# Rank products of two routers in fp32r, and a counter row spread over the partitions

### What is the reference?

```python
x = attention(r, k, v, w, u)              # 3072 x 384
idx = argmax(normed(x) @ normed(emb).T / tau, axis=1)
x[idx == e] = gate * (relu(x[idx == e] @ w1[e]) @ w2[e])        # layer 1
idx = argmax(x @ w_gate, axis=1)
out[idx == e] = gate * eom * (relu(x[idx == e] @ w1b[e]) @ w2b[e])   # layer 2
```

### Which lines change?

The one-hots and the counts of both routers, and copies of the triangle and of the ones, become fp32r, so that the rank products take fp32r operands. In the first router VectorE now sums one-hots and counts into a fp32 tile `placed` and copies that into the fp32r count row in a separate operation, behind a semaphore. In the second router the base of the slots, which stood as `CAP * e` in partition 0 alone, is spread over the partitions as `CAP / 128 * e` (25 e) in each. GpSimd makes the two copies of the constants at the start.

```diff
--- before.py
+++ after.py
@@ -84,6 +84,8 @@
         ident = sb("ident", [P, P])
         ones = sb("ones", [P, P])
         before = sb("before", [P, P])
+        ones_r = sb("ones_r", [P, P], F32R)
+        before_r = sb("before_r", [P, P], F32R)
         iota8 = sb("iota8", [P, E])
         iota_mult = sb("iota_mult", [P, TILES])
         iota_g = sb("iota_g", [P, TT])
@@ -110,7 +112,8 @@
         tau = sb("tau", [P, 2])
         r4 = sb("r4", [P, 10, B])
         z4 = sb("z4", [P, 3, B, E])
-        oh5 = sb("oh5", [P, 2, B + 1, E])
+        oh5 = sb("oh5", [P, 2, B + 1, E], F32R)
+        placed = sb("placed", [P, E])
         accbase = sb("accbase", [P, E])
         sum8 = sb("sum8", [P, E])
         slot4 = sb("slot4", [P, 2, B], I32)
@@ -122,6 +125,7 @@
 
         r1 = sb("r1", [P, 12])
         r8 = sb("r8", [P, 8, E])
+        oha = sb("oha", [P, 2, E], F32R)
         slot2 = sb("slot2", [P, 1], I32)
 
 
@@ -207,7 +211,7 @@
             return {n: sem(prefix + n) for n in names.split()}
 
         landed = [[sem(f"landed{q}_{b}") for b in range(B)] for q in range(2)]
-        rts = [sems("rt0_", "lt_ps lt lg lgc root shifted ex oh cnt rread step slots"),
+        rts = [sems("rt0_", "lt_ps lt lg lgc root shifted ex oh cnt rread base step slots"),
                sems("rt1_", "yt_ps yt_sb row lg shifted sel ex oh cnt slots step")]
         padaddr = [sem(f"padaddr{m}") for m in range(2)]
         tabs = [sem(f"tabs{m}") for m in range(2)]
@@ -353,6 +357,8 @@
             link(gp.memset(ones[:, :], 1.0))
             link(gp.affine_select(out=before[:, :], in_=ones[:, :], compare_op=ALU.is_gt, fill=0.0, base=0,
                                   pattern=[[1, P]], channel_multiplier=-1))
+            link(gp.tensor_copy(ones_r[:, :], ones[:, :]))
+            link(gp.tensor_copy(before_r[:, :], before[:, :]))
             link(gp.iota(iota8[:, :], [[1, E]], base=-E, channel_multiplier=0, allow_small_or_imprecise_dtypes=True))
             link(gp.iota(iota_mult[:, :], [[P, TILES]], base=0, channel_multiplier=0, allow_small_or_imprecise_dtypes=True))
             link(gp.iota(iota_g[:, :], [[1, TT]], base=0, channel_multiplier=0, allow_small_or_imprecise_dtypes=True))
@@ -807,14 +813,16 @@
                 v.wait_ge(rt["cnt"], n + 1)
                 if n % NCHUNK == NCHUNK - 1:
                     v.reduce_sum(sum8[:, :], TOTALS.rearrange("p (b e) -> p e b", e=E), AXX)
-                v.tensor_tensor(z4[:, 2], RANKS.rearrange("p (b e) -> p b e", e=E), oh5[:, n % 2, 1:], ALU.mult)\
+                v.tensor_tensor(z4[:, 2], RANKS.rearrange("p (b e) -> p b e", e=E), oh5[:, n % 2, 1:].bitcast(F32), ALU.mult)\
                  .then_inc(rt["rread"], 1)
-                v.reduce_sum(oh5[:, 1 - n % 2, 0], oh5[:, n % 2].rearrange("p b e -> p e b"), AXX)
+                v.reduce_sum(placed[:, :], oh5[:, n % 2].bitcast(F32).rearrange("p b e -> p e b"), AXX).then_inc(rt["base"], 1)
                 v.wait_ge(rt["rread"], n + 1)
                 if n % NCHUNK == NCHUNK - 1:
                     v.tensor_copy(padi[:, 0, :], sum8[:, :]).then_inc(padaddr[0], 1)
                 step1(n, 12, v.reduce_sum(at, z4[:, 2], AXX))
                 v.tensor_copy(slot4[:, q], at).then_inc(rt["slots"], 1)
+                v.wait_ge(rt["base"], n + 1)
+                v.tensor_copy(oh5[:, 1 - n % 2, 0], placed[:, :])
 
             def split_lo(e, slot, q):
 
@@ -924,7 +932,7 @@
             with v.Else():
                 v.nop()
 
-            ohr, acc, ohi = (r8[:, j, :] for j in range(3))
+            ohr, acc, ohi = oha[:, 0, :].bitcast(F32), oha[:, 1, :].bitcast(F32), r8[:, 2, :]
             logit = r8[:, 4:6, :].rearrange("p a e -> p (a e)")
             NSTEP = 8
             mx, nmx, t2, t10, gsel, se, ex, sec, slotf, ytok = (r1[:, j:j + 1] for j in range(10))
@@ -942,7 +950,7 @@
                 step(1, v.tensor_reduce(mx, logit[:, 0:E], AXX, ALU.max))
                 step(2, v.scalar_tensor_tensor(out=ohi, in0=logit[:, 0:E], scalar=mx, in1=iota8[:, :], op0=ALU.is_equal, op1=ALU.mult))
                 step(3, v.tensor_reduce(t2, ohi, AXX, ALU.min))
-                v.tensor_scalar(ohr, iota8[:, :], t2, t10, ALU.subtract, ALU.is_equal).then_inc(r2["oh"], 1)
+                v.tensor_scalar(oha[:, 0, :], iota8[:, :], t2, t10, ALU.subtract, ALU.is_equal).then_inc(r2["oh"], 1)
                 v.tensor_scalar(nmx, mx, -1.0, None, ALU.mult).then_inc(r2["shifted"], 1)
                 v.wait_ge(r2["oh"], g)
                 v.scalar_tensor_tensor(out=r8[:, 6], in0=logit[:, E:2 * E], scalar=1.0, in1=ohr, op0=ALU.mult, op1=ALU.mult,
@@ -959,7 +967,7 @@
                 v.wait_ge(r2["row"], g)
                 v.tensor_scalar(slot2[:, :], slotf, t10, None, ALU.add)
                 v.tensor_copy(yrow[:, TOK:TOK + 1], ytok)
-                step(5, v.tensor_tensor(acc, acc, ohr, ALU.add))
+                step(5, v.tensor_tensor(oha[:, 1, :], acc, ohr, ALU.add))
                 v.wait_ge(r2["ex"], g)
                 step(6, v.tensor_scalar(ex, ex, 1.0, None, ALU.add))
                 step(7, v.tensor_scalar(sec, se, 1e-9, ex, ALU.add, ALU.mult))
@@ -971,8 +979,7 @@
             link(v.memset(yrow[:, :], 0.0))
             link(v.memset(ytok, PAD))
             link(v.memset(t10, PAD))
-            link(v.memset(acc, 0.0))
-            link(v.tensor_copy(acc[0:1], ecap[0:1, :]))
+            link(v.tensor_copy(oha[:, 1, :], accbase[:, :]))
             v.sem_inc(r2["slots"], 1)
 
             for m in range(2):
@@ -1115,11 +1122,11 @@
             def ranks1(n):
                 pe.wait_ge(r1s["oh"], n + 1)
                 OH = oh5[:, n % 2].rearrange("p b e -> p (b e)")
-                pe.matmul(RANKS, before[:, :], OH[:, E:], start=True, stop=False, skip_group_check=True)
+                pe.matmul(RANKS, before_r[:, :], OH[:, E:], start=True, stop=False, skip_group_check=True)
                 for d in range(B):
-                    last = pe.matmul(RANKS[:, d * E:], ones[:, :], OH[:, 0:(B - d) * E], start=False, stop=(d == B - 1), skip_group_check=True)
+                    last = pe.matmul(RANKS[:, d * E:], ones_r[:, :], OH[:, 0:(B - d) * E], start=False, stop=(d == B - 1), skip_group_check=True)
                 if n % NCHUNK == NCHUNK - 1:
-                    last = pe.matmul(TOTALS, ones[:, :], OH, start=True, stop=True, skip_group_check=True)
+                    last = pe.matmul(TOTALS, ones_r[:, :], OH, start=True, stop=True, skip_group_check=True)
                 last.then_inc(r1s["cnt"], 1)
 
             def step(c, u, b, nu, nb):
@@ -1205,7 +1212,7 @@
                 pe.nop()
 
             r2 = rts[1]
-            ohr, acc = r8[:, 0, :], r8[:, 1, :]
+            ohr, acc = oha[:, 0, :], oha[:, 1, :]
 
             def transpose_y(g):
                 pe.wait_ge(moes[0]["y_sb"], g)
@@ -1222,11 +1229,11 @@
 
             def ranks_y(g, totals=False):
                 pe.wait_ge(r2["oh"], g)
-                pe.matmul(bank[3][:, 32:32 + E], before[:, :], ohr, start=True, stop=False)
-                last = pe.matmul(bank[3][:, 32:32 + E], ones[:, :], acc, start=False, stop=True)
+                pe.matmul(bank[3][:, 32:32 + E], before_r[:, :], ohr, start=True, stop=False)
+                last = pe.matmul(bank[3][:, 32:32 + E], ones_r[:, :], acc, start=False, stop=True)
                 if totals:
-                    pe.matmul(bank[3][:, 48:48 + E], ones[:, :], ohr, start=True, stop=False)
-                    last = pe.matmul(bank[3][:, 48:48 + E], ones[:, :], acc, start=False, stop=True)
+                    pe.matmul(bank[3][:, 48:48 + E], ones_r[:, :], ohr, start=True, stop=False)
+                    last = pe.matmul(bank[3][:, 48:48 + E], ones_r[:, :], acc, start=False, stop=True)
                 last.then_inc(r2["cnt"], 1)
 
             for m in range(2):
```

### Where does the old version spend its time?

One profiled execution on the slowest core, in us unless ns is written; L12 is line 12 of the kernel. 1 busy time (PEld: TensorE's weight loads), 2 busy tenths in 40 slices (PEclk: granted clock), 3 DMA queues, 4 the chain that ended last, 5 costly groups with the idle time before them and its releaser, 6 DMA issues.

```text
span 847.9 us, 21490 instructions
## 1 busy us (share of the span) xinstructions
PE 749.3 (88%) x5583; PEld 660.4 (78%) x5584; DVE 504.2 (59%) x1357; ACT 392.4 (46%) x760; POOL 155.7 (18%) x197
## 2 busy tenths in 40 slices
PE   0689999986389999999999999749999999999994
PEld 0567777775279889898888888738999999999993
DVE  3888898886646756564755757436445362526621
ACT  1456656776044544453644545215435253425520
POOL 2334545554100000000000000000100010000100
PEclk9999989999599999999999999959999999999997
DMA  3455668862733524151523425025334251515110
GB/s 60 112 141 141 161 189 221 221 157 69 259 117 102 171 86 140 38 179 38 169 93 121 132 90 185 30 95 184 122 112 130 86 190 41 186 37 170 54 41 25
DMA packets 50269, 103.75 MB, mean 122 GB/s; under 512 B 7921, under 2 KB 29904, under 8 KB 50224
## 3 DMA queue, kind: packets, MB, share of 16 engines
q1 hardware_dynamic: 30080, 67.77, 26.1%
q10 hardware_dynamic: 15024, 21.17, 9.3%
q0 software_dynamic: 5120, 14.26, 4.7%
HBM read 85.73 MB, written 19.01 MB: 124 GB/s over the span
## 4 chain that ended last, share of the span: by engine, by line
PE 65%; issue 12%; DVE 7%; DMA 4%; POOL 3%; ACT 3%; SPq 3%; ACTq 2%; DVEq 0%; POOLq 0%
PE bank L1253 17%; PE bank L1279 17%; PE bank L1287 10%; PE bank L1258 8%; PE bank L1268 5%; DVE Q L715 3%; DMA rk<-rk_in 3%; PE bank L1220 2%; PE bank L1242 2%; POOL rkp L374 2%; ACT wall L528 2%; DVE SF L724 1%; SPq L265 1%; POOL St L403 1%; PE bank L1213 1%
## 5 line engine op out<-in xcount | busy, mean ns | idle before, releaser
L1253 PE MATMUL bank<-wall,xT_hi 128*128 (+1 forms) x660 | 181.3, 411 | 3.7 <-ACT xT_hi L617 3.7
L1279 PE MATMUL bank<-wall,hT_hi 128*128 x880 | 167.0, 341 | 0.7 <-ACT hT_hi L626 0.5
L1279 PEld LDWEIGHTS bank<-wall,hT_hi 128*128 128x128 f32 x880 | 154.3, 189 | 8.2 <-issue 5.9
L824 DVE TENSOR_TENSOR wall<-raw,wall 128x1024 f32 (+1 forms) x96 | 112.0, 1222 | 61.5 <-ACT wall L528 58.2
L1253 PEld LDWEIGHTS bank<-wall,xT_hi 128*128 128x128 f32 x660 | 120.7, 193 | 24.8 <-issue 3.3
L621 ACT ACTIVATE hs<-bank 128x512 f32<-128x512 f32 x110 | 65.1, 592 | 112.8 <-PE bank L1258 105.6
L528 ACT ACTIVATE wall<-raw 128x1024 f32 (+1 forms) x96 | 95.1, 1050 | 41.1 <-issue 41.1
L626 ACT ACTIVATE hT_hi<-bank 128x512 fp32r<-128x512 f32 x110 | 59.9, 597 | 78.4 <-PE bank L1268 78.4
L1258 PE MATMUL bank<-wall,xT_lo 128*128 (+1 forms) x330 | 95.4, 397 | 0.3 <-DVE xT_lo L983 0.3
L1287 PE MATMUL bank<-wall,hT_lo 128*128 x440 | 91.2, 349 | 0.0
L443 POOL DMA_INDIRECT sorted<-yrow,slot x28 | 27.3, 974 | 309.7 <-DVE yrow L966 309.7
(11 more groups left out here) (192 smaller groups left out, 977.9 us busy)
## 6 DMA issues: line engine op xcount, KB each, us to landing
raw<-wall_in SPq DMA_DIRECT2D x96, 512.0 KB, 3.8
xin<-sorted ACTq DMA_DIRECT2D x59, 194.0 KB
rk<-rk_in SPq DMA_DIRECT2D x48, 192.0 KB
wb<-w_in SPq DMA_DIRECT2D x48, 96.0 KB
v_in<-v_src ACTq DMA_DIRECT2D x24, 192.0 KB, 4.2
vT<-vT_in ACTq DMA_DIRECT2D x48, 96.0 KB, 4.8
sorted<-padrow SPq DMA_DIRECT2D x16, 194.0 KB, 2.2
sorted<-yrow,slot POOLq DMA_INDIRECT x28, 2.6
```

Of the source, the lines that this page charges most:

```text
L824: v.tensor_tensor(w_lo[:, slot, cols], raw[:, q], w_hi[:, slot, cols].bitcast(F32), ALU.subtract).then_inc(w_split, 1)
L1253: pe.matmul(bank[n][:, :], xT_hi[:, k, :], w[:, bass.ds(slot, 1), cols].rearrange("p o n -> p (o n)"), start=(k == 0 and w is w_hi), stop= ...
L1279: pe.matmul(bank[2][:, 0:DM], hT_hi[:, j, :], w[:, bass.ds(slot, 1), W2 + j * DM:W2 + (j + 1) * DM].rearrange("p o n -> p (o n)"), start=( ...
```

### How fast was the old version?

| | |
|---|---|
| time, median of 3 runs | 850.36 us (845.18 to 851.23) |
| time of the profiled execution | 849.58 us |
| its span in the trace | 847.9 us |
| mean granted clock of TensorE | 0.959 |
| busy: TensorE products | 749.3 us (88%) |
| busy: TensorE weight loads | 660.4 us (78%) |
| busy: VectorE | 504.2 us (59%) |
| busy: ScalarE | 392.4 us (46%) |
| busy: GpSimd | 155.7 us (18%) |
| 350 to 450 us (first expert layer): TensorE / VectorE / ScalarE | 98.89 / 62.33 / 50.16 us |
| 50 to 150 us (attention): TensorE / VectorE / ScalarE | 91.02 / 86.89 / 63.75 us |
| GpSimd: constants done, then idle, first product | 7.01 us, 21.06 us idle, 28.06 us |

### Faster or slower?

New time over old: 0.9908, so faster.

The changed kernel takes 841.68 us, median of 6 runs (838.45 to 843.46), against 849.08 us for the kernel before, median of 6 (845.18 to 851.23). The ratio is 0.9908, 95% interval 0.9884 to 0.9931: 7.8 us faster by the ratio (5.9 to 9.9), 0.9%. The profiled execution took 843.46 us, with a span of 840.5 us.

What follows compares the result with a forecast made beforehand. TensorE was taken to bound the second router, the first router's stage to wait for other engines. The sum was -4.8 (second router) - 1 (first router) + 1 (VectorE's copies), about -5 us: 845.5 us, range 840.5 to 851.

Steps and rivals of the forecast that it cites:

- The direction and the place: Second router, TensorE setting the pace: two fewer records a tile, about 4.8 us; whole kernel about 5 us faster.
- All 28 tiles count, those interrupted by ScalarE too: Second router: the saving lies on the path in all 28 tiles, since ScalarE had waited for TensorE before.
- The price of a record, 85 ns: Second router's rank products: 0.34 us a tile for four records, 85 ns each; two fewer save 0.17 us.
- The first router: 1 us gained on TensorE, 1 us lost through VectorE's copies: First router: 60 records become 30, about 3 us, 1 us counted; VectorE's six copies add about 1 us.
- VectorE's and GpSimd's added copies: First router: VectorE's six copies, under 0.2 us each, add about 1 us; GpSimd's two constant copies cost nothing.
- The way to the other side: Second router: fp32r products at 190 ns each, 0.38 us instead of 0.34, 1.1 us more over 28 tiles; 852.5 us.

Runs made afterwards that it cites:

- the six traces: One trace each: kernel before, full change, second router alone, first router alone, counts back in fp32, two fp32r products more; 25-tile stretches from 278.84 to 285.42 us.
- a variant: Changed kernel with the second router's product of ones and counts back in fp32, triangle and one-hots left in fp32r: 849.99 us, one run.

### Why was the prediction right, and which term was too small?

The main cause of the measured gain: in the loop over the expert tiles of the first layer TensorE sets the pace, and the second router's two rank products stand in its fixed order. In fp32 they are four records of the trace (two for each product), in fp32r two, and the loop is 0.25 us shorter for each tile: 25 tiles took 285.42 us before and 279.15 us after, 6.27 of the 7.4 us between the two spans. With only the second router changed, 25 tiles took 278.84 us and the kernel 842.08 us, ratio 0.9927 (0.9899 to 0.9956); with two more fp32r products put into each tile, the stretch was back at 285.18 us.

- **The direction and the place.** The forecast was about 5 us less, nearly all from the second router, with TensorE bounding. It was 7.8 us by the ratio (5.9 to 9.9), or 0.9%, so the 5 us were too few; the direction and the place were right. The forecast time of 845.5 us was 3.8 us too high: the gain was too small in it, and it started from 850.36 us, where the kernel before took 849.08 us in the six runs beside the changed one. The measured 841.68 us lies in the stated range of 840.5 to 851 us, but only 1.2 us from its lower end.
- **All 28 tiles count, those interrupted by ScalarE too.** Right for the 25 distances between tiles that were compared. The seven at a change of expert, where ScalarE makes the chain longer, went from 11.89 to 11.64 us in the mean, the 18 plain ones from 11.23 to 10.98: the same gain. For the last tiles it is not shown. The last two stand behind the loop, the very last after a wait of 1.30 us for VectorE's one-hots, and the distance from the 26th tile to the 27th, 10.48 us before and 10.60 after, lies between 9.26 and 12.06 us in the six traces without following the number of records.
- **The price of a record, 85 ns.** This is the term that was mis-sized. The four records add 0.34 us to the chain of waits in a tile; the prediction divided that by four, called the quotient a lower bound for one and took it as the price. In the changed kernel the chain gives the first record behind the transposes only 0.01 us and the next 0.11 us, and before, the four fit 0.01 + 3 x 0.11. Taking two away therefore takes 0.22 us in the chain, not 0.17, and 0.25 us in the distance between tiles. Over 28 tiles that would be 6.2 or 7.0 us instead of 4.8. The starts of the weight loads before show it directly, at 419.90, 420.12 and 420.34 us for two, two and the next: 0.11 us apart.
- **The distance between two loads.** It is 0.11 us in the trace. The Trainium skill, page "TensorE: Matmul & The Clock Gate", section "LDWEIGHTS (loading the stationary operand)", says that a weight load takes the number of its columns divided by 1.2, in ns: an estimate by that page of 107 ns for the 128 columns here. The trace's distance agrees with it; the duration recorded for one load is 0.19 us.
- **The first router: 1 us gained on TensorE, 1 us lost through VectorE's copies.** Only the sum of the two was tested, and it holds within what can be measured: with the first router changed alone the ratio was 0.9996 (0.9976 to 1.0016), between 2.0 us faster and 1.4 us slower. Its products stand where TensorE waits for others: it idled 8.2 us before the first of them, and 6.9 us still after the change. Only in the last chunk did they delay VectorE: before the change it waited 0.89 us there for the last of them, and after it no more. From its operation on the flag to the start of the next weight split, VectorE took 3.53 us before (209.48 to 213.01) and 2.55 us after (211.91 to 214.46), the added copy included. So the 1 us gained has a place in the trace, but no run shows it in the total.
- **VectorE's and GpSimd's added copies.** VectorE's copies were priced at about 1 us in all. One lasts 0.17 us, but in the last chunk the next operation starts 0.07 us after it does (214.39 and 214.46 us), so the price was rather too high; the busy time stayed at 504 us. That GpSimd's copies would cost nothing was right: it idled 20.24 us behind its constants instead of 21.06, and its first product began at 27.93 us instead of 28.06.
- **The way to the other side.** The prediction allowed that an fp32r product of eight columns might take the 190 ns of one with 384, for 852.5 us in all. It did not come to that: one added 0.11 us to the chain.

What stays open: of the 0.25 us a tile, 0.22 lie between the start of the transposes ahead of the rank products and the start of the products behind them (0.69 to 0.47 us, mean of 25 tiles). Of the remaining 0.03 us, 0.016 lie in the eight products that follow (1.498 to 1.482 us to the start of the next group); why they are quicker is not known. The rest between the loop's share and the total, about 1 us, is smaller than the differences between executions.

### What carries over to other kernels?

Where TensorE is the bound, count the records of small products: here an fp32 product of eight columns cost two records of about 0.12 us each and an fp32r product one, so the rank products of one-hots, counts and triangles, which are small integers, cost half as much in fp32r. Price a record taken out of a run by the distance between the starts of neighbouring weight loads, 0.11 us here; a piece of the chain divided by its count, 85 ns here, is too low when most of the first record's distance is put down to the group ahead. The same edit in a stage that waits for other engines brought nothing measurable (ratio 0.9996, 0.9976 to 1.0016), though it removed 30 records. Where the gain is about as large as the spread of single times, a stretch between two marks of the trace tells more: here one run of a variant took 849.99 us although its stretch of 25 tiles was 2.8 us shorter than before.

### What was not expected of the hardware?

- Four fp32r records and the four records of two fp32 products take the same time to 0.01 us a tile (11.407 and 11.417 us, one trace each): the type of a record has no price of its own here. Nor had changes of type one that shows: with fp32 transposes, an fp32r product, an fp32 one and then fp32r again, a tile took 11.305 us with three records, about midway between 11.166 with two and 11.417 with four.
- The first fp32r rank product behind the transposes adds 0.01 us to the chain, against 0.11 us for the one that follows.
- The Trainium skill, page "FP8 and Floating Point Precision", section "TensorE Precision Notes", says that true fp32 takes 4 passes through the array. The trace of the kernel before records two matmuls and two weight loads for each fp32 product, 56 of each for 28 tiles; whether a record holds more than one pass can't be seen at eight columns.
